# A Fourier filter and two feed-forward networks on one core: fewer warm-up matmuls, finer first loads, and four reorderings

### Which function is being tuned?

```python
x = irfft(rfft(x, axis=1) * (filt_r + 1j * filt_i))        # x: 4 x 3008 x 256
x = x.reshape(12032, 256)
r = maximum(x @ w_in, 0.0)                                 # w_in: 256 x 2048
x = (r * r) @ w_out                                        # w_out: 2048 x 256
g = x @ w_gate                                             # w_gate, w_val: 256 x 1536
out = ((g * sigmoid(g)) * (x @ w_val)) @ w_out2            # w_out2: 1536 x 256
```

### What was edited?

Five places are touched. The loads of the first element's x are cut into other pieces, and the table `w1_half` comes in three pieces where it came in two. The warm-up is 7 matmuls and not 14, and the single ones between the first `s1_0` jobs are gone. In the first network's pairs `seed_right1` stands ahead of one split on VectorE. The first s1 job of the loop is run in the next step, ahead of that step's own. In the tail, one down item is run ahead of the last `p4`, and two joins stand behind all splits on VectorE.

```diff
-        CUTS = [0, 2, 4, 6, 8, 10, 12, 14, 15, 16]
-        HALF_CUTS = [0, 2 + 4 * PAIR * (ROWS // 2), 2 + PGS * PAIR * (ROWS // 2)]
+        CUTS = [0, 1, 2, 4, 6, 8, 10, 12, 14, 16]
+        HALF_CUTS = [0] + [2 + j * PAIR * (ROWS // 2) for j in (4, 8, PGS)]
...
-        w1_half_loaded = [sem(f"w1_half_loaded{k}") for k in range(2)]
+        w1_half_loaded = [sem(f"w1_half_loaded{k}") for k in range(3)]
...
+        FIRST_S1 = S1_AT[0][0]
...
             for k in range(len(CUTS) - 1):
-                if k in (0, 2):
-                    load_w1_half(k // 2)
+                if k in (0, 3, 4):
+                    load_w1_half((0, 3, 4).index(k))
                 load_x0(k)
...
                 if lo >= 4:
                     dve.wait_ge(w1_half_loaded[1], 16)
+                if lo >= 8:
+                    dve.wait_ge(w1_half_loaded[2], 16)
...
                         if m:
                             low_g1(m - 1, LOW_RIGHT)
                             square1(m - 1, LOW_LEFT)
+                        seed_right1(m)
+                        if m:
                             low_g1(m - 1, LOW_LEFT)
-                        seed_right1(m)
                         square1(m, UP_LEFT)
...
                 if n == last_down(PAIRS2 - 1, M6) + 2:
                     last_c12()
-                if n == last_down(PAIRS2 - 1, M7) + 1:
-                    add_u3(PAIRS2 - 1)
-                    last_c22()
+            add_u3(PAIRS2 - 1)
+            last_c22()
             add_c21(PAIRS2 - 1)
...
-            warm_up(14)
+            warm_up(7)
             for j in range(PGS):
                 s1_0(j)
-                if j in (1, 3, 5, 7):
-                    warm_up(1)
...
                 if n >= HELD:
                     down1(n - HELD)
-                j = s1_at(n)
-                if j is not None:
-                    s1(j)
+                for j in [] if n == FIRST_S1 else [s1_at(m) for m in ((n - 1, n) if n == FIRST_S1 + 1 else (n,))]:
+                    if j is not None:
+                        s1(j)
...
                 slot(s, 3)
+            down(TAIL)
             p4(QUADS - 1)
-            for n in range(TAIL, len(ITEMS)):
+            for n in range(TAIL + 1, len(ITEMS)):
                 down(n)
```

### What does the profiler show before the change?

The page is one execution under the profiler, slowest core; times in us unless marked ns, Lnnn a source line. Parts: engine busy times, 40 slices in busy tenths (PEclk is TensorE's granted clock), DMA queues, the critical chain, the costliest instruction groups (busy, mean ns, idle before and its releaser), DMA issues. The chain is left out here.

```text
span 2237.6 us, 32165 instructions
## 1 busy us (share of the span) xinstructions
PE 2218.7 (99%) x10245; PEld 1824.9 (82%) x10245; DVE 1678.1 (75%) x2460; ACT 1438.3 (64%) x2610; POOL 822.8 (37%) x759
## 2 busy tenths in 40 slices
PE   9999999999999999999999999999999999999998
PEld 6888888888888888888888788888888888888887
DVE  6667776655677777777775778888878878878778
ACT  5666676654566666666665666676666676666665
POOL 4212222211012112210000856656657557557535
PEclk9999999999999999999999999999999999999999
DMA  9856676755112212201106444444445444444442
GB/s 289 234 164 186 188 220 204 210 160 178 43 43 102 97 48 102 99 36 38 38 1 247 160 151 152 136 167 156 142 145 168 146 152 153 150 156 153 143 152 95
DMA packets 128697, 313.44 MB, mean 140 GB/s; under 512 B 15036, under 2 KB 52124, under 8 KB 128528
## 3 DMA queue, kind: packets, MB, share of 16 engines
q1 hardware_dynamic: 114624, 275.84, 38.0%
q0 software_dynamic: 13904, 35.55, 5.1%
HBM read 240.81 MB, written 70.52 MB: 139 GB/s over the span
## 5 line engine op out<-in xcount | busy, mean ns | idle before, releaser
L1973 PE MATMUL psum<-zq_hi,up_w 128*128 128x512 f32 (+1 forms) x1008 | 390.2, 387 | 1.3 <-DVE d_full L1760 0.6
L1975 PE MATMUL psum<-zq_hi,up_w 128*128 128x512 f32 (+1 forms) x1008 | 388.2, 385 | 0.0
L1974 PE MATMUL psum<-zq_lo,up_w 128*128 128x512 f32 (+1 forms) x1008 | 388.1, 385 | 0.0
L1540 DVE TENSOR_TENSOR g_lo<-g_more,g_hi 128x512 fp32r<-128x512 f32 (+1 forms) x357 | 325.6, 922 | 0.2
L1973 PE MATMUL psum<-g_hi,m_hi 128*128 128x512 f32 (+1 forms) x768 | 301.7, 393 | 0.6
L1975 PE MATMUL psum<-g_hi,m_lo 128*128 128x512 f32 (+1 forms) x768 | 296.1, 386 | 0.0
L1974 PE MATMUL psum<-g_lo,m_hi 128*128 128x512 f32 (+1 forms) x768 | 295.6, 385 | 0.0
L1177 ACT ACTIVATE g_hi<-g_full 128x512 fp32r<-128x512 f32 x224 | 141.7, 633 | 190.1 <-DVE g_full L1703 160.8
L1096 POOL TENSOR_TENSOR g_more<-g_more,g_more 128x512 f32<-128x512 f32 (+1 forms) x158 | 218.9, 1386 | 80.6 <-DVE g_lo L1540 66.9
L1177 ACT ACTIVATE g_hi<-g_more 128x512 fp32r<-128x512 f32 (+1 forms) x357 | 220.6, 618 | 34.8 <-PE psum L1975 32.7
L1720 DVE SCALAR_TENSOR_TENSOR prod<-psum,act_out 128x512 f32<-128x512 f32 (+1 forms) x160 | 106.1, 663 | 181.9 <-ACT act_out L1308 181.8
(11 more groups left out here) (171 smaller groups left out, 4981.3 us busy)
## 6 DMA issues: line engine op xcount, KB each, us to landing
up_w<-u_scratch SPq DMA_DIRECT2D x144, 896.0 KB, 4.6
filt_in<-filt SPq DMA_DIRECT2D x36, 512.0 KB, 4.8
zq_raw<-z_scratch SPq DMA_DIRECT2D x44, 256.0 KB, 5.1
out<-o SPq DMA_DIRECT2D x44, 256.0 KB, 5.7
x_in<-x SPq DMA_DIRECT2D x48, 192.0 KB, 4.8
A_scratch<-a_out SPq DMA_DIRECT2D x48, 192.0 KB, 2.3
a_in<-A_scratch SPq DMA_DIRECT2D x36, 256.0 KB, 3.4
B_scratch<-b_out SPq DMA_DIRECT2D x36, 256.0 KB, 2.3
```

Of the source, the lines that this page charges most:

```text
L1540: return nc.vector.tensor_tensor(dst, full, as_f32(hi), ALU.subtract)
L1973: nc.tensor.matmul(dst, wh, vh, start=start, stop=False, skip_group_check=True)
L1974: nc.tensor.matmul(dst, wh, vl, start=False, stop=False, skip_group_check=True)
L1975: return nc.tensor.matmul(dst, wl, vh, start=False, stop=stop, skip_group_check=True)
```

### What were the times without the change?

| what | value |
| --- | --- |
| median time | 2240.05 us |
| the profiled execution's own time | 2239.43 us |
| its span | 2237.6 us |
| TensorE busy | 2218.7 us (99%) |
| VectorE busy | 1678.1 us (75%) |
| ScalarE busy | 1438.3 us (64%) |
| GpSimd busy | 822.8 us (37%) |
| granted clock, 0 to 12 us | 1.00 |
| TensorE busy from 940 to 1180 us (the first network's pairs) | 239.30 of 240 us |
| share of the DMA engines, 0 to 20 us | 0.93, 249 GB/s |

### What was predicted before the run?

The prediction took TensorE, busy for 99% of the span, to bound the kernel. It summed 2.6 (front) + 0.4 (loop) + 0.6 (tail) = 3.6 us saved, for 2236.4 us, with a range of 2234.6 to 2238.8.

### What happened to the run time?

New time over old: 1.0028, so close to no change.

| what | value |
| --- | --- |
| median time of 22 executions | 2247.62 us (2236.94 to 2253.20) |
| kernel before, measured beside it, 22 executions | 2240.57 us (2238.65 to 2242.21) |
| ratio to before, with its 95% interval | 1.0028 (1.0019 to 1.0037) |
| the profiled execution's own time | 2253.20 us |
| its span | 2251.4 us |

The change makes the kernel slower, and it makes its time scatter: over 16.3 us where the kernel before scatters over 3.6. The profiled execution is the slowest of them, so its ledger says what goes wrong in the worst case, not what goes wrong on the median.

What follows compares the result with a forecast made beforehand.

Steps and rivals of the forecast that it cites:

- The front gives 2.6 us: At the start, cutting the warm-ups was to save 4.3 us, of which late x data leaves 2.6 us.
- The rival: First transform: TensorE keeps the slow pace through all 16 jobs, ending about 4 us later, 2243 us; chance of slower 0.03.
- What stands behind the first transform shifts whole with it: Behind the first stage: what follows waits on TensorE, not on the filter, so the front's gain carries through whole.
- The loop's job a step later gives 0.4 us: In the loop: a 1.30 us idle before the first s1 job goes, a new wait of some 0.9 us comes.
- The two joins behind the splits give 0.6 us in the tail: At the end: TensorE waits 0.70 us for a split behind two VectorE joins; moving them gives 0.6 us.
- the earlier down item only trades one wait for another: In the tail: the earlier down item fills a wait but meets the next split, gaining nothing.
- The earlier seed moves nothing: In the pairs: TensorE is busy for 239.30 of 240 us, so the earlier seed gains nothing.

### Why was the prediction wrong?

The main cause of the measured outcome is the shortened warm-up. In the profiled execution it lets TensorE reach the first transform at 4.61 us and not at 7.40, ahead of its data; TensorE runs dry for 1.22 us, its granted clock falls from 1.00 to 0.50, and the rest of that transform runs at 1.2 GHz, 23.87 us for 112 records where 128 records and four warm-up matmuls took 15.4. With the warm-up put back whole, and all else as changed, the median was 2238.59 us, 9.0 us below the changed kernel's 2247.62. With the short warm-up alone on the kernel before it was 2250.00 us against 2240.47. With twelve further warm-up matmuls between the jobs, none of them ahead of the third, where the changed kernel ran dry, the median was 2242.10 us, and three executions of twelve took 2245 us or more, where sixteen of the changed kernel's 22 did.

The two runs on the warm-up show that its shortening is the cause. That the drought is the link is read from the order of events: two profiles with the short warm-up have an idle of 1.22 and 1.30 us and a fall of the clock 0.4 and 1.5 us behind its end. With the whole warm-up, an idle of 4.84 us made by later loads was followed by the same fall, and the kernel took 2257.65 us. That an idle as short as 1.2 us does it by itself is not shown.

- **The front gives 2.6 us: wrong, and this is the step that failed.** The prediction took the cut warm-ups as time that can be had back, and let the arrival of the last data alone bound the stage. Two executions of 22 have its number: they took 2236.94 and 2237.32 us, 3.6 and 3.3 us below the median before, where the sum foresaw 3.6, though one of its terms, that of the loop, was wrong, and no profile shows how these two came to it; with the short warm-up alone two of ten took 2237.9 us, 2.6 us below. Ten others have a mean granted clock of 0.993 to 0.995; the profiled one is among them, and in it the loop starts 10.09 us late instead of 2.6 us early. The prediction had counted the arrival of the last x pieces, but not that the early ones make TensorE wait: it speaks of "gaps while x arrives" only in its rival.
- **The rival: near the mark, mis-sized and given too small a chance.** It had TensorE keep the slow pace of the first warm-ups for all 16 jobs, at 2243 us; in the profiled execution TensorE reached the full pace and lost it again. Slower by over 0.2% had a chance of 0.03. Sixteen of 22 executions took 2245 us or more. The size was not worked out from the rows: a record costs 0.213 us at 1.2 GHz and 0.114 us at 2.4, so 112 of them cost 11.1 us more; with the drought of 1.2 us, less 2.8 us for the earlier start and 1.2 for the single warm-ups, that is 8.3 of the 9.0 us measured, where the rival had 4.
- **What stands behind the first transform shifts whole with it: right in kind.** From the end of the transform to the start of the loop took 40.6 us before and 41.7 us after; the 1.1 us more are the transposes and the first transform behind them, still at 0.50.
- **The loop's job a step later gives 0.4 us: wrong.** The new wait behind the weight split was foreseen, at 0.9 us in place of 1.30. It was 2.75 us in the changed kernel and 2.5 us with the job moved alone, since ScalarE converts the second piece of w_in before the next x, and that piece's load lands late (ScalarE waited 2.79 and 2.50 us for it). It was 1.1 us with fourteen warm-ups in front and 2.0 us with the whole warm-up back. So the wait varies from run to run with the load, and the two jobs pay for it together. In the changed kernel the clock fell to 0.50 behind it for some 3 us, which cost 1.6 us more; it fell likewise behind a wait of 2.0 us in the profile of the kernel with the drought of 4.84 us, and not behind waits of 1.1, 1.2, 2.0 and 2.5 us in four others. What the move does to the time alone is not resolved: 2241.28 us against 2240.47, ratio 1.0002 (0.9994 to 1.0011).
- **The two joins behind the splits give 0.6 us in the tail: right.** From the start of the last matmul of the last `p7` to the end of the span took 22.2 us before and 21.4 after. The wait of 0.70 us that stood behind the two joins is gone. That the earlier down item only trades one wait for another was right too: the wait at `p4` went from 0.65 to 0.13 us, and those of the next two down items from 0.08 and 0.48 to 0.63 and 0.50 us.
- **The earlier seed moves nothing: right.** TensorE was busy for 239.25 of 240 us in the pairs, against 239.30. From the first product of the pairs to the first of the second network took 606.3 us before and 606.1 after.

The profile page had one warning that was passed over. The warm-up matmuls ran at 0.436 us each and the jobs behind them at full pace, so the kernel before crosses from the one to the other just before its first job. The Trainium skill, in "TensorE: Matmul & The Clock Gate", section "What's actually happening", puts it that "the default state is throttled, and activity releases the throttle". The traces here agree in that the first matmuls are slow (0.436 us, against 0.25 for the same matmul put between later jobs) though the records show a granted clock of 1.00 for them. They also show that activity alone was not enough: once fallen, the clock stayed at 0.50 for the remaining 23.4 us of the transform, in which TensorE was busy all the time. The same page's section "HAM oscillation — how this bites in real kernels" tells of a kernel whose waits for DMA, of some 3 to 5 us, throw the clock down over and over; here a fall came once in the first transform, and behind a shorter wait, 1.22 us.

Open: six of the 22 executions took 2249 us or more with a mean granted clock of 0.999 or 1.000, and with the short warm-up alone four of ten did. The fall of the clock does not explain these, and no profile was taken of such a one. They may be cases of the prediction's rival, in which TensorE never left the pace of the first warm-ups, which the records would also show as 1.00. By an estimate from the slow records, 128 of 0.213 us from 4.61 us on would end at 31.9 us, as late as the 31.74 us of the profiled execution; but it was not seen. What is seen is that the moment at which the full pace sets in differs: behind the same seven warm-ups the first 14 records took 2.60 us in one profile, and the first 16 took 2.04 us in that of the changed kernel, which then ran dry.

### What carries over to other kernels?

Warm-up matmuls at the start are not only waste to be cut: they also hold TensorE back until enough data is there that it will not run dry. Before cutting them, lay the arrival of every early piece beside the time at which TensorE would want it, and price a drought not by its own length but by the half clock that can follow it, here for 27 us. And look at every execution, not at the median alone: a change that adds a few microseconds of gain in some and ten of loss in others shows itself first in the scatter.

### What did the runs show of the hardware?

- A drought of 1.22 us, 6.6 us from the start of the span, was followed by a granted clock of 0.50; one of 1.30 us near 10 us likewise; one of 4.84 us too, and there all five executions took 2253.95 us or more. Later, in the loop, idles of 2.75 and 2.0 us were each followed by 0.50 for some 3 us, while others of 1.1, 1.2, 1.3, 2.0 and 2.5 us were not, in one profiled execution each: the length of an idle alone did not decide it.
- Being busy does not by itself lift the clock. The 96-column float32 matmuls of the first transform ran 23.83 us without a gap at a mean clock of 0.51, and in the kernel before the same matmuls ran 7.28 us at 1.00 without letting it fall. It came back at 35.6 us, in the first 512-column matmuls behind the transposes; in the loop, under 512-column fp32r matmuls, it came back within 3 to 4 us.
- The granted clock in the records reads 1.00 over the first warm-ups, which yet ran at 0.436 us each; 14 of them took 5.13 to 6.11 us in different profiles, which is a part of the scatter of the kernels that begin with fourteen.
